# Attention and feed-forward on one core: copies, piece sums, first loads and splits moved to other engines and earlier steps

### What is the reference?

```python
def _attn_ref(q, k, v):                      # each (4, 8, 1152, 64)
    B, H, S, D = q.shape
    factor = 2
    scale = 1.0 / np.sqrt(D)
    q_pool = q.reshape(B, H, S // factor, factor, D).mean(axis=3)
    scores = scale * np.matmul(q_pool, k.transpose(0, 1, 3, 2))
    scores = scores - np.max(scores, axis=-1, keepdims=True)
    attn = np.exp(scores)
    attn = attn / (np.sum(attn, axis=-1, keepdims=True) + 1e-09)
    return np.matmul(attn, v).astype(np.float32)

def _moe_ref(x, w_in, w_out):                # (2304, 512), (512, 2048), (2048, 512)
    h = x @ w_in
    sp = np.where(h > 20.0, h, np.log1p(np.exp(np.minimum(h, 20.0))))
    g = h * np.tanh(sp)
    return (g @ w_out).astype(np.float32)
```

### Which lines change?

ScalarE copies both wide banks of a transposed tile; VectorE copies the third bank and the next pair's keys and queries. The weighing of the piece sums goes from VectorE to GpSimd, where the product for tile r+1 stands ahead of the normalization of tile r, and VectorE's sum and reciprocal come one step later. The small buffers get six slots for four, and the tiles are transposed five steps after their scores for four. The first pair's queries and half of its keys are loaded by ScalarE's queue. The splits of x and w_in for the first feed-forward units are cut into 8 and 12 pieces and made within the last 36 steps of attention, for which three w_in_hi buffers and w_out_hi buffers 5 to 7 change places in SBUF. The Mish and the split of its output for the first unit are made inside the step loop.

```diff
-    LAG = 4
+    LAG = 5
+    SUM_LAG = 2
-    K_AT = [0, 2, 4]
+    K_AT = [1, 2, 4]
...
         def wait_kept(eng, r, j):
 
-            if j == 1:
+            if j == 2:
                 eng.wait_ge(kept_dve, r + 1)
             else:
-                eng.wait_ge(kept_act, 2 * r + (1 if j == 0 else 2))
+                eng.wait_ge(kept_act, 2 * r + j + 1)
...
         HIDDEN_AT = [N_TILES, N_TILES + 2]
+        MISH_AT = N_TILES + 2
+        W_AT = [N_TILES - 36 + 2 * n for n in range(12)]
+        X_AT = [N_TILES - 8 + n for n in range(8)]
...
-            load_k(0)
-            load_q(0)
+            load_k(0, (0,))
+            load_q(1)
             load_k(1)
-            load_q(1)
             load_v(0)
             load_v(1)
...
             for p in range(2, PAIRS):
+                load_q(p)
                 load_k(p)
-                load_q(p)
...
+            def weigh(r):
+
+                pool.wait_ge(exp_done, 2 * r + 2)
+                pool.wait_ge(shrink_done, r + 1)
+                if r >= N_S:
+                    pool.wait_ge(sum_done, r + 1 - N_S)
+                pool.tensor_tensor(row_sum[:, r % N_S, 0:2], piece_sum[:, r % N_S], shrink[:, r % N_S],
+                                   ALU.mult).then_inc(weighed, 1)
...
             sum_q(1)
+            weigh(0)
             for r in range(N_TILES):
                 if r % 9 == 6 and r // 9 + 2 < PAIRS:
                     sum_q(r // 9 + 2)
+                if r + 1 < N_TILES:
+                    weigh(r + 1)
                 normalize(r)
...
+            def first_x_hi_part(n):
+                a, cols = x_piece(n)
+                act.wait_ge(x_done, 2 * HP)
+                act.activation(x_hi[:, a, cols], xT[:, a, cols], ACT.Copy).then_inc(x_hi_done, 1)
+
+            def first_w_in_hi_part(i):
+                n, a = w_piece(i)
+                act.wait_ge(w_in_loaded, 16 * NG)
+                act.activation(w_in_hi[n][:, a], w_in_raw[:, n, a], ACT.Copy).then_inc(w_in_hi_done, 1)
...
-            for i in range(3):
-                keep_keys(i)
-            for i in range(3):
-                keep_queries(i)
+            load_q_pair(act, 0)
+            load_k_half(act, 0, 1)
             for step in range(STEPS):
                 if 0 <= step - 1 - LAG < N_TILES:
-                    keep_turned(step - 1 - LAG, 2)
-                kind, i = prep_of(step - 1) if step else (None, 0)
-                if kind:
-                    (keep_keys if kind == "keys" else keep_queries)(i)
+                    keep_turned(step - 1 - LAG, 1)
+                if step in W_AT:
+                    first_w_in_hi_part(W_AT.index(step))
+                if step in X_AT:
+                    first_x_hi_part(X_AT.index(step))
                 if step < N_TILES:
                     exps(step, 0)
                     exps(step, 1)
...
-                if step == N_TILES:
-                    act.wait_ge(w_in_loaded, 16 * NG)
-                    x_hi_part(0)
-                    w_in_hi_part(0)
-                    w_in_hi_part(1)
-                    w_in_hi_part(2)
+                if step == MISH_AT:
+                    mish(0)
...
             def sum_tile(r):
 
-                dve.wait_ge(exp_done, 2 * r + 2)
-                dve.wait_ge(shrink_done, r + 1)
-                dve.tensor_tensor(row_sum[:, r % 4, 0:2], piece_sum[:, r % 4], shrink[:, r % 4],
-                                  ALU.mult).then_inc(weighed, 1)
                 dve.wait_ge(weighed, r + 1)
-                dve.reduce_sum(sums[:, r % 4:r % 4 + 1], row_sum[:, r % 4, :], axis=AX.X).then_inc(sum_done, 1)
+                dve.reduce_sum(sums[:, r % N_S:r % N_S + 1], row_sum[:, r % N_S, :], axis=AX.X).then_inc(sum_done, 1)
...
+            def keep_keys(i):
+                p, j = divmod(i, 3)
+                dve.wait_ge(kp_full, i + 1)
+                dve.tensor_copy(kT[p % 2][:, j * CW:(j + 1) * CW], prep_bank("keys", i)).then_inc(k_done, 1)
+
+            def keep_queries(i):
+                p, j = divmod(i, 3)
+                dve.wait_ge(qp_full, i + 1)
+                dve.tensor_scalar(qT[p % 2][:, j * CW:(j + 1) * CW], prep_bank("queries", i), SCALE, None,
+                                  ALU.mult).then_inc(q_done, 1)
 
             def keep_turned(r):
-                dve.wait_ge(turned[1], r + 1)
+                dve.wait_ge(turned[2], r + 1)
                 wait_pT_free(dve, r)
-                dve.tensor_copy(turned_to(r, 1), turned_from(r, 1)).then_inc(kept_dve, 1)
+                dve.tensor_copy(turned_to(r, 2), turned_from(r, 2)).then_inc(kept_dve, 1)
...
+            for i in range(3):
+                keep_keys(i)
+            for i in range(3):
+                keep_queries(i)
             for step in range(STEPS):
+                if 0 <= step - 1 - LAG < N_TILES:
+                    keep_turned(step - 1 - LAG)
+                kind, i = prep_of(step - 1) if step else (None, 0)
+                if kind:
+                    (keep_keys if kind == "keys" else keep_queries)(i)
+                if step - 1 in W_AT:
+                    first_w_in_lo_part(W_AT.index(step - 1))
+                if step - 1 in X_AT:
+                    first_x_lo_part(X_AT.index(step - 1))
                 if step < N_TILES:
                     max_piece(step, 0)
                     max_piece(step, 1)
                     max_tile(step)
-                if 0 <= step - LAG < N_TILES:
-                    keep_turned(step - LAG)
-                if 0 <= step - 1 < N_TILES:
-                    sum_tile(step - 1)
-                if step == N_TILES:
-                    x_lo_part(0)
-                    w_in_lo_part(0)
-                    w_in_lo_part(1)
-                    w_in_lo_part(2)
+                if 0 <= step - SUM_LAG < N_TILES:
+                    sum_tile(step - SUM_LAG)
+                if step == MISH_AT:
+                    split_g(0)
```

More of the change, by code:

```diff
@@ L51, in pooled_attention_mish_ffn @@
     N_P = 9
-    LAG = 4
+    N_S = 6
+    LAG = 5
+    SUM_LAG = 2
     VISITS = [[(0, 2), (2, 4), (4, 6), (6, 8), (8, 9)], [(0, 3), (3, 5), (5, 7), (7, 9)]]
-    K_AT = [0, 2, 4]
+    K_AT = [1, 2, 4]
     Q_AT = [3, 5, 7]
@@ L149, in pooled_attention_mish_ffn @@
         v_sb = [place(f"v{i}", [PART, KB, 2, D]) for i in range(2)]
[L151 to L155, removed]
+        neg_max = place("neg_max", [PART, N_S, 2])
+        low = place("low", [PART, N_S])
+        piece_sum = place("piece_sum", [PART, N_S, 2])
+        shrink = place("shrink", [PART, N_S, 2])
+        row_sum = place("row_sum", [PART, N_S, 3])
         factor = place("factor", [PART, 2, 2])
-        sums = place("sums", [PART, 4])
-        recip = place("recip", [PART, 4])
+        sums = place("sums", [PART, N_S])
+        recip = place("recip", [PART, N_S])
+        attention_end = at[0]
         W_B = 4 * KT_N * GF * PART
@@ L174, in pooled_attention_mish_ffn @@
         x_lo = over("x_lo", [PART, KT_N, CH], F32R, X_B)
-        for n in range(3):
-            w_in_hi[n] = over(f"w_in_hi{n}", [PART, KT_N, GF * PART], F32R, W_B)
+        w_out_raw, w_out_lo, w_out_hi = [None] * NG, [None] * NG, [None] * NG
+        for n in range(5, NG):
+            w_out_hi[n] = over(f"w_out_hi{n}", [PART, GF, DM], F32R, W_B)
         o_sb = [over("o_sb0", [PART, DM], F32, 4 * DM, early_end)]
@@ L184, in pooled_attention_mish_ffn @@
         spot[0] = pT_at[0]
-        w_out_raw, w_out_lo, w_out_hi = [None] * NG, [None] * NG, [None] * NG
         def raw_and_lo(n, limit=None):
@@ L194, in pooled_attention_mish_ffn @@
             raw_and_lo(n)
-        for n in range(NG):
+        for n in range(5):
             w_out_hi[n] = over(f"w_out_hi{n}", [PART, GF, DM], F32R, W_B)
+        assert spot[0] >= attention_end
+        for n in range(3):
+            w_in_hi[n] = over(f"w_in_hi{n}", [PART, KT_N, GF * PART], F32R, W_B)
         o_sb.append(over("o_sb1", [PART, DM], F32, 4 * DM))
@@ L304, in pooled_attention_mish_ffn, with w_piece, x_piece, x_parts @@
         HIDDEN_AT = [N_TILES, N_TILES + 2]
+        MISH_AT = N_TILES + 2
+        W_AT = [N_TILES - 36 + 2 * n for n in range(12)]
+        X_AT = [N_TILES - 8 + n for n in range(8)]
+        def w_piece(n):
+            return n // 4, n % 4
+        def x_piece(n):
+            return n // 2, slice(n % 2 * (CH // 2), (n % 2 + 1) * (CH // 2))
+        def x_parts(c):
+            return len(X_AT) + c
+        def w_in_parts(n):
+            return 4 * (n + 1) if n < 3 else 12 + n - 2
         def y_tiles(c):
@@ L328, in stores_before, with load_k_half, load_q_pair @@
             return 16 * sum(1 if c < B else 2 for j, (c, _) in enumerate(Y_TILES[:i]) if j % 2 == i % 2)
+        def load_k_half(eng, p, half):
+            own, other = half * HALF, (1 - half) * HALF
+            rows, shifted, t = slice(own, own + HALF), slice(other, other + HALF), KB // 2 + 1 - half
+            eng.dma_start(k_raw[rows, 0:t, 0, :], k_d[p, 0, rows, 0:t]).then_inc(k_loaded, 16)
```

(88 more changed lines are left out.)

### What did one profiled run look like?

The page is one execution under the profiler, slowest core; times in us unless marked ns, Lnnn a source line. Parts: engine busy times, 40 slices in busy tenths (PEclk is TensorE's granted clock), DMA queues, the critical chain, the costliest instruction groups (busy, mean ns, idle before and its releaser), DMA issues.

```text
span 917.0 us, 19285 instructions
## 1 busy us (share of the span) xinstructions
PE 873.0 (95%) x7406; PEld 653.6 (71%) x7406; DVE 513.6 (56%) x1104; ACT 467.7 (51%) x1229; POOL 374.2 (41%) x340
## 2 busy tenths in 40 slices
PE   4989999999999999999996989999999999999998
PEld 3656666666667666666664778888888888888896
DVE  2979888888888888888898153322121112112210
ACT  3868878878788887788786152210012101100110
POOL 1688778877787778776876000000000000000000
PEclk9999999999999999999998999999999999999999
DMA  5902331133113321232010130000001000100010
GB/s 133 258 16 65 79 80 29 53 79 79 37 44 80 79 53 35 72 79 62 20 29 1 60 125 1 1 33 14 1 1 46 1 0 1 46 1 1 1 46 23
DMA packets 92314, 42.65 MB, mean 47 GB/s; under 512 B 77632, under 2 KB 83776, under 8 KB 92224
## 3 DMA queue, kind: packets, MB, share of 16 engines
q1 hardware_dynamic: 92224, 41.43, 16.9%
HBM read 36.70 MB, written 4.72 MB: 45 GB/s over the span
## 4 chain that ended last, share of the span: by engine, by line
PE 76%; DVE 10%; ACT 5%; issue 4%; SPq 4%; DMA 1%; POOL 1%; ACTq 0%; DVEq 0%
PE o_ps L553 13%; PE s_ps L473 10%; PE s_ps L577 7%; PE s_ps L578 7%; PE s_ps L579 7%; DVE neg_max L750 5%; PE ring L599 5%; PE ring L598 5%; PE ring L600 5%; PE ring L500 5%; DVE row_sum L760 3%; PE ring L529 3%; PE o_ps L598 2%; PE o_ps L599 2%; PE o_ps L600 2%
## 5 line engine op out<-in xcount | busy, mean ns | idle before, releaser
L422 POOL TENSOR_TENSOR probs<-probs,factor 128x1152 f32<-128x1152 f32 x144 | 303.6, 2108 | 11.3
L649 ACT ACTIVATE probs<-s_ps,neg_max 128x576 f32<-128x576 f32 x288 | 211.4, 741 | 81.2 <-DVE neg_max L750 79.9
L750 DVE TENSOR_REDUCE neg_max<-s_ps 128x1 f32<-128x576 f32 x288 | 205.1, 752 | 54.9 <-PE s_ps L473 54.2
L473 PE MATMUL s_ps<-kT,qT 64*128 64x288 f32 (+1 forms) x1280 | 204.3, 436 | 11.7 <-ACT probs L649 10.9
L793 DVE CAST g_hi<-t_sb 128x1024 fp32r<-128x1024 f32 x36 | 25.0, 694 | 269.4 <-PE ring L600 260.9
L553 PE MATMUL o_ps<-pT,v 128*64 128x320 f32 (+1 forms) x1152 | 171.4, 419 | 0.4 <-ACT xT L671 0.4
L695 ACT ACTIVATE t_sb<-s_ps 128x1024 f32<-128x1024 f32 x36 | 36.9, 1026 | 252.8 <-PE s_ps L579 251.4
L665 ACT ACTIVATE pT<-ring 128x512 f32<-128x512 f32 (+1 forms) x288 | 127.3, 442 | 30.5 <-PE ring L534 27.7
L473 PEld LDWEIGHTS s_ps<-kT,qT 64*128 64x128 f32 (+1 forms) x1280 | 114.6, 181 | 38.5 <-ACT probs L649 27.7
L577 PE MATMUL s_ps<-x_hi,w_in_hi 128*128 128x512 f32 (+1 forms) x320 | 119.2, 372 | 9.7 <-DVE w_in_lo L776 6.6
L500 PEld LDWEIGHTS ring<-ident,probs 64*128 64x128 f32 x2304 | 105.1, 139 | 24.4 <-issue 14.5
(11 more groups left out here) (52 smaller groups left out, 978.9 us busy)
## 6 DMA issues: line engine op xcount, KB each, us to landing
v<-in_v_dram SPq DMA_DIRECT2D x32, 288.0 KB, 4.1
q_raw<-in_q_dram SPq DMA_DIRECT2D x16, 512.0 KB, 3.9
k_raw<-in_k_dram SPq DMA_DIRECT2D x64, 80.0 KB, 2.7
k_raw<-in_k_dram SPq DMA_DIRECT2D x64, 64.0 KB, 2.6
w_in_raw<-in_moe_w_in_dram SPq DMA_DIRECT2D x8, 512.0 KB, 8.0
w_out_raw<-in_moe_w_out_dram SPq DMA_DIRECT2D x8, 512.0 KB, 5.3
out_dram<-o_sb SPq DMA_DIRECT2D x16, 256.0 KB, 2.3
q_tail<-in_q_dram SPq DMA_DIRECT2D x32, 32.0 KB, 3.3
```

The lines of the kernel that those rows point to most:

```text
L422: pool.tensor_tensor(pieces, pieces, by, ALU.mult).then_inc(p_ready, 1)
L473: last = pe.matmul(dst, qT[p % 2][rows, q_cols(g, n)], kT[p % 2][rows, k_cols(g, half, j)], start=True, stop=True)
L649: act.activation(probs[r % N_P][:].rearrange("p (a c) -> p a c", a=2)[:, :, j * PW:(j + 1) * PW], scores_of(j), ACT.Exp, bias=neg_max[:, r ...
L750: dve.reduce_max(neg_max[:, r % 4, j:j + 1], scores_of(j), axis=AX.XY, negate=True).then_inc(max_done, 1)
```

### What were the times without the change?

| what | before |
|---|---|
| median of 3 runs | 918.14 us (915.7 to 920.14) |
| profiled execution | 918.8 us, span 917.0 us |
| mean granted TensorE clock | 0.993 |
| TensorE matmul busy | 873.0 us (95%) |
| VectorE busy | 513.6 us (56%) |
| ScalarE busy | 467.7 us (51%) |
| GpSimd busy | 374.2 us (41%) |
| DMA | 42.65 MB, mean 47 GB/s |

### What was expected?

The prediction took TensorE to bound the kernel: 918 us, less 9 at the end of attention, less 8 in the loop, plus 1 for split pieces, less 2 at the start, made 900 us, range 888 to 912.

### Did it help?

New time over old: 1.0164, so slower.

| what | before | after |
|---|---|---|
| median | 918.84 us (915.7 to 920.14, 4 runs) | 933.57 us (932.56 to 934.05, 4 runs) |
| ratio, 95% interval | | 1.0164 [1.0136, 1.0192] |
| span of the profiled run | 917.0 us | 932.1 us |
| first maximum of tile 0 | 16.8 us | 13.6 us |
| tiles 27 to 108, us a tile | 3.336 | 3.458 |

The lower rows are worked out from the starts of the tiles' maxima and of TensorE's matmuls in the two traces. Both ends of attention became shorter. The loop became longer: by 0.12 us a tile for most of it, and by 0.46 us a tile in the last 35 tiles, where the pieces of the splits now stand.

A forecast was written before the change was run, and what follows sets the result against it.

The forecast's parts named there:

- ScalarE takes a 599 ns copy for what it gives up, which is about even: Attention loop: ScalarE's gained copy of 599 ns was taken to about equal the copies it hands to VectorE.
- some 3.5 us in 100 is the most to be had in the loop: Attention loop: TensorE is busy 96.4 of 100 us, so at most 16 us over the loop could be gained.
- GpSimd still fits: Attention loop: GpSimd, at 79 us in 100, gets a small product more and still has room.
- GpSimd sets the pace: Attention loop: weighing before each normalization adds 0.2 us for 144 tiles, 29 us, giving 936 us; slower had chance 0.07.
- the weighing on VectorE, 474 ns a tile, is mostly waiting: Attention loop: 474 ns for 2 elements looks like waiting, and VectorE loses it by the change.
- the early splits give 9 us and their pieces cost 1 us: End of attention: 6.6 us idle and 2.6 us of half clock saved; pieces inside the loop may cost VectorE 1 us.
- All of the loop had been given 8 us: Attention loop: half of TensorE's idle time was expected back, 8 us.
- the start gives 2 us: Kernel start: halving the queue of eight key loads, issued in about 4.8 us before the first transposes, gives about 2 us.

### Why was the prediction wrong?

The forecast was 900 us and faster; the kernel took 933.57 us for 918.84 us, 1.6% more (ratio 1.0164, 95% interval 1.0136 to 1.0192). The main cause is that ScalarE now copies both wide banks of a transposed tile, and VectorE the third bank and the next pair's keys and queries: with the copies shared as before, and all else of the change kept, the kernel took 884.93 us, so the new share costs 49 us.

Of these, 17 us are shown to come from the place of the second wide copy on ScalarE: moved ahead of the small exponential and of the copy of the attention output, at the same work, it gave 17 us back (916.41 us). The other half of the exchange, the copies that VectorE got ahead of its maxima, gave 4 us back by the medians and 8 us by the ratios when they were cut from 0.84 to 0.34 us (929.42 us). That the rest, too, hangs mostly on ScalarE's second wide copy is argued and not shown: in 63 of 81 tiles of the changed kernel TensorE's transposes start at most 0.20 us behind the end of that copy. What is left of VectorE's copies in that run, and the second wide copy taken away with the rest kept, were not tried by themselves.

The 49 us depend on the early splits: with the splits as before the new share of the copies costs 39 us (928.43 against 889.39 us). And some 4 us of the 49 lie in the first 18 tiles (the next maximum came at 72.6 us for 68.2 us), where the granted clock was 0.60 in 15 to 30 us of the changed kernel and 1.00 with the copies as before. What made that difference stays open; the copies alone do not explain it, since the kernel with the splits as before, whose program is the same up to there, had 0.77.

**The step that failed: "ScalarE takes a 599 ns copy for what it gives up, which is about even".** The two sums were even, and ScalarE was busy for 81 us in 100 before and 80 us after. The place was not even. What ScalarE gave up, the third bank and the keys and queries of the next pair, it had copied at the head of its step, while it waited for VectorE's maxima. Its timeline in the kernel before (start us, us, what, idle before):

```profile
199.82 0.28 ACT L665 ACTIVATE pT<-ring 128x128 f32<-128x128 f32 x1
199.98 0.51 ACT L634 ACTIVATE kT<-ring 128x384 f32<-128x384 f32 x1
200.68 0.74 ACT L649 ACTIVATE probs<-s_ps,neg_max 128x576 f32<-128x576 f32 x1 [0.20 <-DVE neg_max L750]
```

After these copies it still waited 0.20 us for the maximum. What ScalarE took stands behind the exponentials, and TensorE needs it before the next transposes. VectorE had done that copy while ScalarE was at the exponentials (from 201.42 to 202.11 us of the same step). In the chain of waits of the changed kernel the path is now scores, maximum, two exponentials, wide copy (0.49 us), small exponential (0.18), wide copy (0.50), transposes. The gap from the start of a tile's last score matmul to the start of the next transposition grew from a mean of 0.15 to 0.49 us, and with the copies as before it was 0.13 us. Part of it came back elsewhere, since TensorE's weight loads for the scores waited less for exponentials (1.6 us in 100 to 400 us instead of 15.8): 3.336 us a tile became 3.458.

**That some 3.5 us in 100 is the most to be had in the loop was too low.** It took the 96.4 us that TensorE was busy in 100 as its work. With the copies as before the loop ran at 3.173 us a tile instead of 3.336, 4.9% less, and TensorE showed 99.28 us busy in 100. By these figures TensorE was busy for some 3.21 us a tile before and 3.15 us there, with the same matmuls, so some of the busy time was not work; that waits were hidden under overlapping matmuls would explain it and is not shown. The Trainium skill says in "Perfetto Trace Analysis", section "Identifying the Most-Contended Engine", that matmul busy share is not a good measure of how close a kernel is to the roofline. The numbers here agree.

**That GpSimd still fits, and the feared way to a slower time, that GpSimd sets the pace.** It fits: its products of 128x2 took 0.2 us, and its normalizations ended at least 4.6 us before TensorE took up the tile (tiles 27 to 107, median 6.5 us). The slow outcome came by another way than the one named.

**That the weighing on VectorE, 474 ns a tile, is mostly waiting.** Right, and worth more than was put on it: with copies and splits as before, the kernel took 907.53 us with the weighing on VectorE and 889.39 us with it on GpSimd, 18 us less. All of the loop had been given 8 us.

**That the early splits give 9 us and their pieces cost 1 us.** TensorE's idle time at the end of attention and the granted clock of 0.50 behind it did go. The size of the cost failed: in the changed kernel the last 35 tiles of attention took 3.728 us each with the pieces and 3.417 us without, 11 us. A piece of the w_in split for VectorE, 1.10 us on average, stands ahead of the maxima of its step, and the maxima head the chain that the second wide copy had made longer. With the splits put back whole the changed kernel got 5 us faster (928.43 us). In the old share of the copies the same pieces took 0.72 us on average and cost 2.8 us, and the early splits were worth 4.5 us in all (884.93 against 889.39 us).

**That the start gives 2 us.** Right in kind: the first maximum came at 13.6 us instead of 16.8.

In sum, with the medians of kernels that differ by one step each: 13 us for loads, slots and later steps, 18 us for the weighing and 4.5 us for the splits were gained, and 49 us for the copies lost. That is 13 us slower; 15 us were measured, the kernel before being 1.9 us slower beside the first of these steps. In another order the parts have other sizes, as the splits show: a gain of 4.5 us in the old share of the copies and a loss of 5 us in the new.

### What carries over to other kernels?

Before work is moved between two engines, place it in both programs and ask what stands ahead of it and who waits behind it; equal busy time says nothing of that. In this kernel the copy that frees a bank cost little on the engine that was free when the bank filled, and much behind the exponentials on another. And when a change has several parts, one bad part can hide a good one: here the parts that looked like a few microseconds made the kernel 3.7% faster than before (ratio 0.9631, 0.9605 to 0.9658) once the copies went back.

### What did the runs show of the hardware?

In these traces a VectorE product with two inputs in SBUF waited for the end of a GpSimd operation that was running, though it has only 2 elements a partition. The timeline of the kernel before, VectorE's weighing of 2 elements a partition and GpSimd's normalization:

```profile
202.03 2.01 DVE L760 TENSOR_TENSOR row_sum<-piece_sum,shrink 128x2 f32<-128x2 f32 x1
...
215.83 0.69 DVE L772 COPY pT<-ring 128x512 f32<-128x512 f32 x1
216.44 0.15 DVE L760 TENSOR_TENSOR row_sum<-piece_sum,shrink 128x2 f32<-128x2 f32 x1
```

```profile
201.91 2.11 POOL L422 TENSOR_TENSOR probs<-probs,factor 128x1152 f32<-128x1152 f32 x1
```

The long one ends at 204.04 us, 0.02 us behind GpSimd's end at 204.02; without a wait it takes 0.15 us. Of the 144 weighings 78 took over 0.3 us; 66 of these ended within 25 ns behind the end of a normalization, and the other 12 as close behind the end of one of GpSimd's sums of queries. The pieces of the w_in split show the same in the changed kernel: the one that met no running GpSimd operation took 412 ns, and the other 11, of 484 to 2236 ns, ended 0.28 us behind the end of a GpSimd operation. On GpSimd the same weighing took 192 to 202 ns throughout, in the run with copies and splits as before. The Trainium skill, in "GPSIMD Engine Reference", section "Specifications", says that GpSimd shares its SBUF interfaces with VectorE and contends with instructions that have two SBUF inputs. The traces agree, and show such an instruction held up to the end of the whole GpSimd operation, in all 78 slow weighings.
